# The call's two numbers loaded by a transfer of their own, TensorE's two attention paths in the other order, and three smaller moves of work to ScalarE

## The chip, the cores and the metric

The kernel runs on one core of a Trainium2 chip. The time is device microseconds (us) of one launch; the profile adds, for one execution, when each engine (PE = TensorE, DVE = VectorE, ACT = ScalarE, POOL = GpSimd, SP = the engine that mostly issues transfers) worked and what it waited for.

## The reference, cut to what matters

Attention over 2 batches, 8 heads, 768 positions of width 64, with a window; then a routed layer of 8 experts; then a mixing layer. All in float32.

```python
keep = (pos[None, :] < n_global) | ((rel >= 0) & (rel < n_local))      # n_global = 8, n_local = 96
scores = scale * q @ k.T - slopes * dist
a = softmax(where(keep, scores, -1e9));   x = (a @ v)                   # (2, 768, 512)
e = argmax(x @ w_gate), or the expert of the token before where sigmoid(x @ w_local) >= 0.5
x = softmax(x @ w_gate)[e] * (relu(x @ w1[e]) @ w2[e])
theta = x @ w_theta
u = x + w_tok_r @ (x * cos(theta)) + w_tok_i @ (x * sin(theta))
out = u + relu(u @ w_ch)
```

`n_global` and `n_local` are inputs. They decide at run time which of two attention paths is taken: `windows` (the keys of two tiles of 128 are enough) or `whole_rows` (all 768). With 8 and 96 it is `windows`.

## The kernel before, in words

Each engine has a program of its own, written out by hand; semaphores order them, and instructions of one engine run in the order written.

**Start.** SP and ACT issue the first transfers. `cst` is a table of constants; its first part (321 KB, columns `numbers`, `key_near`, `rel_near`) comes first on SP's queue and holds the two numbers. ACT issues one transfer, the keys of head 0. POOL (L586 to L598) waits for the table, turns the numbers into floats, and works out in seven small steps the flag `is_banded`: L597 writes the flag's inverse and lifts `s_path` to 1, L598 the flag itself and lifts it to 2. DVE builds `levels` (the bias of a window) from the same table, and then splits keys and queries of head 0 into a high part and a low part (`k_lo`, `q_lo`, L881). PE meanwhile multiplies zeros (`blank`; `keep_running(36, 5)` in L1243, so 36 products, each two records in the trace), which keeps it busy. Then it waits for `s_path` 2, reads the flag and branches. Its program has `windows` first and `whole_rows` behind it, so that it runs on into `windows` and has to jump over `whole_rows` at its end. `whole_rows` is written out for 48 pairs (some 1,800 products on PE). ACT has the same order; DVE already has `whole_rows` (short there, a loop) first, and waits for `s_path` 1 alone.

**Attention.** 48 pairs g (head h = g // 6, query tile i = g % 6) in rounds r of two. In round r:

- PE: the scores of pairs 2r+2 and 2r+3 (L1255; 128 columns where i is 0, else 256), the products with v of the pairs that `values_at(r)` names (L1317), `turn_back` of a group of three pairs (L1280), and the transposes of pairs 2r and 2r+1 (L1300).
- DVE: `bias` of 2r+2 and 2r+3 (L959, scores plus levels and the row's minimum), the copy of a finished group's result for odd groups (`second_half`, `outT[:, 1]`, L890), copies of transposed probabilities (L947, L949, L940), and `normalise` of a group (L895, L897, L907, L914, and L923, which adds `part` to `lg`, all three of its operands in SBUF).
- ACT: the exponentials of 2r+2 and 2r+3 (L688), the copy of a finished group for even groups (`first_half`, `outT[:, 0]`, L681), the copy of 2r+1's transposed probabilities (L696) unless r is a multiple of 3, and `keys_high(h)`, the high part of the keys of a head to come (L671). A head takes three rounds. `keys_high(r // 3 + 2)` stands at the end of round r where r % 3 is 1.
- POOL, for each head 1 to 7: `q_hi` (L606), `q_lo` (L609), then, once ACT's `keys_high` is there, `k_lo` (L483, two instructions), then the levels of the head after (L615). PE's scores of pair 6h wait for `k_lo` of head h.

PE's values of pairs 3, 4, 5 of a head go to the bank that the even group's copy `outT[:, 0]` clears, so they wait for it (`s_ot0`). Group 15 is the last; its copy `outT[:, 1]` is made by DVE (`second_half(15)`), and PE's `turn_back(15)` waits for that.

**Routing.** Small DVE steps and small PE products in turn (L1039 to L1093) work out for each token an expert tile and a place in it. PE's first is L1368. `at_place` (12 tiles of 128x128, one for each 128 tokens) holds in each row a token's code where the column is the token's place; DVE writes all 12 (L1095), and PE multiplies each with `in_tile` as it comes (L1393). The sum plus `NO_TOKEN` is `token_at`, the list of rows that POOL gathers (L625). PE then multiplies zeros, `keep_running(11, 4)` (L1395), turns the gathered rows (L1401) and begins with the expert tiles.

**Experts and mixing.** 16 expert tiles of 13.0 us each, PE without a gap (119.4 to 328 us), then the mixing layer to the end. Nothing of the change stands there.

Of the kernel before, what the change touches and what calls it, by code (L numbers as in the profile page):

```python
# [35 lines left out]
TOKENS = B * S  # L36
MAP = SLOT_TILES + 1
HALF = S // 2
REL = S + (QT - 1) * P
# [23 lines left out]
_WIDTHS = [("numbers", 2), ("key_near", WINDOW), ("rel_near", NARROW.stop - NARROW.start), ("ident", P), ("before", P), ("ones", P), ("first", NT), ("erev", NT * E), ("starts", E * NT),  # L63
           ("carry", E * NT), ("place", P), ("token", NT), ("tile", NT * MAP)]
COL, _at = {}, 0
# [6 lines left out]
def constants():  # L72
    t = np.zeros((P, NCONST), np.float32)
    p = np.arange(P)[:, None]
    def put(name, a):
        t[:, COL[name][0]:COL[name][1]] = a

    rel = p - np.arange(REL)[None] + (QT - 1) * P
    rel = np.where(rel >= 0, rel * FIRST_SLOPE, BIG)
    put("rel_near", rel[:, NARROW])  # L80
    put("key_near", np.arange(WINDOW)[None])
    put("ident", np.eye(P))
    put("before", p < np.arange(P)[None])
    put("ones", 1.0)
    first = np.zeros((P, NT))
    first[0, ::QT] = 1.0
    put("first", first)
    put("erev", np.tile(E - np.arange(E), NT)[None])
    put("starts", np.tile(np.where(np.arange(NT) > 0, np.arange(NT) * P, -1), E)[None])
    put("carry", np.tile(np.arange(NT) > 0, E)[None])  # L90
    put("place", np.arange(P)[None])
    put("token", p + np.arange(NT)[None] * P - NO_TOKEN)
    put("tile", np.tile(np.arange(MAP), NT)[None])
    return t, np.concatenate([rel, np.broadcast_to(np.arange(S)[None], (P, S))], axis=1).astype(np.float32)
# [93 lines left out]
def program(nc, q2, kx, vx, w_gates, w_experts, w_theta, w_tok_rT, w_tok_iT, w_ch,  # L188
# [5 lines left out]
    with ExitStack() as ctx:  # L194
# [19 lines left out]
        s_blank = sem("blank")  # L214
        s_table_in = sem("table_in")
        s_rest_in = sem("rest_in")
        s_ot0 = sem("ot0")
# [25 lines left out]
        s_in_tile = sem("in_tile")  # L243
        s_at_place = sem("at_place")
        s_g_act = sem("g_act")
        s_g_dve = sem("g_dve")
# [72 lines left out]
        nloc_f = sb("nloc_f", [P, 2])  # L319
        nloc_p = sb("nloc_p", [P, 2])  # L320
        tiny_s = sb("tiny_s", [P, GROUP * B])
        wg = sb("wg", [P, H, TURNED])
# [58 lines left out]
        home = sb("home", [P, 2, NT])  # L381
        at_place = sb("at_place", [P, NT, P], F32R)
        in_tile = sb("in_tile", [P, NT, MAP], F32R)
        end_routing = cursor[0]
# [197 lines left out]
        def _(pool):  # L582
            pool.memset(one[:], 1.0).then_inc(s_one, 1)

            reach, most, least = (reach_f[:, j:j + 1] for j in range(3))
            pool.wait_ge(s_table_in, 16)  # L586
            pool.tensor_copy(nloc_p[:], con("numbers").bitcast(I32)).then_inc(s_flag, 1)
            pool.wait_ge(s_flag, 1)
# [73 lines left out]
        @block.scalar  # L662
        def _(act):
            act.dma_start(k_raw[:, 0, :], kx[0]).then_inc(k_in[0], 16)

# [25 lines left out]
            def windows():  # L691
# [18 lines left out]
                for r in range(PAIRS // 2):  # L710
                    for g in (2 * r + 2, 2 * r + 3):
                        if g < PAIRS:
                            exponentials(g)
                    if r % 3 == 2:
                        first_half(2 * (r // 3))
                    if not both_by_vector(r):
                        turned(2 * r + 1)
                    if r % 3 == 1 and r // 3 + 2 < H:
                        keys_high(r // 3 + 2)

            def whole_rows():
# [15 lines left out]
            act.wait_ge(s_g_dve, 1)  # L737
            act.activation(gate_f[:], gate_e[:], ACT.Exp).then_inc(s_g_act, 1)
            def hidden(t):
                for half, (done, high) in enumerate(((s_m_h0, s_m_r0), (s_m_h1, s_m_r1))):  # L740
# [99 lines left out]
        def _(dve):  # L840
# [94 lines left out]
            def windows():  # L935
# [29 lines left out]
                for r in range(ROUNDS):  # L965
# [3 lines left out]
                    if r % 3 == 0 and r:  # L969
                        if r // 3 <= H:  # L970
                            second_half(2 * (r // 3) - 1)
# [64 lines left out]
            def along(a, inner):  # L1036
# [56 lines left out]
                              ALU.is_equal).then_inc(s_in_tile, 1)  # L1093
            for n in range(NT):
                dve.tensor_scalar(at_place[:, n, :], con("place"), place[:, n:n + 1], con("token")[:, n:n + 1],  # L1095
                                  ALU.is_equal, ALU.mult).then_inc(s_at_place, 1)
# [5 lines left out]
            dve.wait_ge(s_inverse, 1)  # L1102
            dve.tensor_scalar(token_at[:, 1:], ps[:, 3, 0:MAP], float(NO_TOKEN), None, ALU.add).then_inc(s_map, 1)

# [131 lines left out]
        def _(pe):  # L1236
# [5 lines left out]
            pe.wait_ge(s_blank, 1)  # L1242
            keep_running(36, 5)  # L1243

# [39 lines left out]
            def windows():  # L1284
# [21 lines left out]
                def values(g):  # L1306
# [14 lines left out]
                    last.then_inc(s_av, 1)  # L1321

                scores_of(0)
                scores_of(1)
# [38 lines left out]

            either(pe, which_path(pe), windows, whole_rows)

# [25 lines left out]
            for n in range(NT):  # L1391
                pe.wait_ge(s_at_place, n + 1)
                last = pe.matmul(ps[:, 3, 0:MAP], at_place[:, n, :], in_tile[:, n, :], start=(n == 0), stop=(n == NT - 1))  # L1393
# [183 lines left out]
```

## Time and profile before

| | |
|---|---|
| median of 3 runs | 512.64 us (512.34 to 512.86) |
| the profiled execution | 513.58 us, of which the span in the trace is 510.7 us |
| PE busy | 492.2 us of the span (96%) |
| DVE, ACT, POOL busy | 275.1, 205.5, 101.9 us |
| attention (PE's first scores to its last `turn_back`) | 11.3 to 99.2 us |
| routing | 99.2 to 119.4 us |
| granted TensorE clock | 0.50 between 104.4 and 118.0 us, else 1.00 |

A line of the timeline has the start in us, the duration in us, the engine, the line of the kernel, the operation with what it writes and reads, the number of instructions merged in it, and in brackets how long the engine was idle before and who released it.

### The profile page before, as it was taken

The numbers are of one execution on the slowest core, as the hardware profiler recorded it, in microseconds if no ns is written. First come the engines' busy times: TensorE is split into PE (matmuls) and PEld (weight loads), VectorE is DVE, ScalarE is ACT, GpSimd is POOL, SyncE is SP. The second block draws the span as 40 slices with busy tenths as digits, with TensorE's granted clock in tenths as the row PEclk, the third lists the DMA queues.
The fourth block names the chain that finished last, engine by engine and source line by source line (L and its number), as shares of the span: only waits on it lengthen the run. The fifth ranks groups of instructions, "written<-read, shape, count | busy, mean of one in ns | idle before, by whom it ended". The sixth has DMA issues, their size and how long they took to land.

```text
span 510.7 us, 9337 instructions
## 1 busy us (share of the span) xinstructions
PE 492.2 (96%) x3356; PEld 430.5 (84%) x3356; DVE 275.1 (54%) x642; ACT 205.5 (40%) x422; POOL 101.9 (20%) x113
## 2 busy tenths in 40 slices
PE   9899999759999999999999999999999999999997
PEld 8788888549999999999999999877888878888885
DVE  5688888774115141424423421778877675444243
ACT  4978887312114141414414454645553242222010
POOL 3998680011111111111111111000000000000000
PEclk9999999958999999999999999999999999999999
DMA  8645318623949283838947301050000000000012
GB/s 334 237 150 198 124 53 332 239 64 114 390 165 349 103 331 116 313 129 309 377 192 285 115 24 41 24 207 0 2 1 0 1 0 22 21 22 21 22 62 82
DMA packets 20696, 71.14 MB, mean 139 GB/s; under 512 B 2734, under 2 KB 5806, under 8 KB 16432
## 3 DMA queue, kind: packets, MB, share of 16 engines
q1 hardware_dynamic: 17872, 63.88, 33.2%
q0 software_dynamic: 2640, 6.30, 3.5%
q8 instruction: 23, 0.38, 0.3%
q10 hardware_dynamic: 144, 0.44, 0.2%
q14 instruction: 17, 0.14, 0.1%
HBM read 62.49 MB, written 10.49 MB: 143 GB/s over the span
## 4 chain that ended last, share of the span: by engine, by line
PE 84%; DVE 10%; issue 4%; ACT 2%; DVEq 0%; ACTq 0%
PE ps L1385 44%; PE ps L1414 22%; PE ps L1240 4%; PE ps L1317 3%; PE ps L1280 3%; PE ps L1300 2%; PE ps L1255 2%; PE ps L1401 1%; PE ps L1489 1%; PE ps L1450 1%; DVE raw L959 1%; ACT z_hi L810 1%; DVE z L1158 1%; DVE x_tok L1190 1%; DVE z_lo L1135 1%
## 5 line engine op out<-in xcount | busy, mean ns | idle before, releaser
L1414 PEld LDWEIGHTS ps<-xT,w_sb 128*128 128x128 f32 x1024 | 116.7, 192 | 1.8 <-DVE xT L1130 0.6
L1414 PE MATMUL ps<-xT,w_sb 128*128 128x128 f32 x1024 | 117.0, 275 | 0.4 <-DVE xT L1130 0.4
L1116 DVE SCALAR_TENSOR_TENSOR hT_lo<-ps,hT_hi 128x512 fp32r<-128x512 f32 x32 | 22.1, 690 | 98.1 <-ACT hT_hi L743 98.0
L1125 DVE TENSOR_TENSOR w_lo<-w_sb,w_hi 128x1024 fp32r<-128x1024 f32 x32 | 37.0, 1220 | 38.9 <-ACT w_hi L773 38.9
L688 ACT ACTIVATE prob<-raw,row_min 128x256 f32<-128x256 f32 (+1 forms) x96 | 45.9, 480 | 14.5 <-DVE row_min L959 14.5
L1385 PE MATMUL ps<-w_hi,hT_hi 128*128 128x512 f32 x128 | 51.2, 400 | 0.0
L1385 PE MATMUL ps<-w_lo,hT_hi 128*128 128x512 f32 x128 | 49.9, 390 | 0.0
L1385 PE MATMUL ps<-w_hi,hT_lo 128*128 128x512 f32 x128 | 49.9, 390 | 0.0
L743 ACT ACTIVATE hT_hi<-ps 128x512 fp32r<-128x512 f32 x32 | 19.1, 597 | 72.5 <-PE ps L1414 72.5
L749 ACT COPY yout<-ps 128x512 f32<-128x512 f32 x16 | 9.4, 587 | 71.1 <-PE ps L1385 71.1
L773 ACT CAST w_hi<-w_sb 128x1024 fp32r<-128x1024 f32 x32 | 31.1, 1044 | 12.5 <-DVE first_tile L1101 12.5
L959 DVE CUSTOM_DVE_ANT_0 raw<-ps,levels 128x256 f32<-128x256 f32 (+1 forms) x96 | 32.6, 394 | 2.6 <-PE ps L1255 2.6
L643 POOL DMA_INDIRECT y_rows<-yout,rows_out x16 | 16.4, 1026 | 77.5 <-ACT yout L749 77.5
L1385 PE MATMUL ps<-z_hi,wtr_hi 128*128 128x512 f32 x72 | 29.0, 403 | 0.0
L1317 PE MATMUL ps<-probT,v_sb 128*64 128x128 f32 x352 | 25.7, 281 | 3.3 <-ACT outT L681 2.0
L1385 PE MATMUL ps<-z_hi,wti_hi 128*128 128x512 f32 x72 | 28.3, 393 | 0.0
L1385 PEld LDWEIGHTS ps<-w_hi,hT_lo 128*128 128x128 f32 x128 | 24.0, 188 | 5.0
L1385 PE MATMUL ps<-z_hi,wtr_lo 128*128 128x512 f32 x72 | 28.1, 391 | 0.0
L1385 PE MATMUL ps<-z_hi,wti_lo 128*128 128x512 f32 x72 | 28.0, 389 | 0.0
L1385 PE MATMUL ps<-z_lo,wti_hi 128*128 128x512 f32 x72 | 28.0, 389 | 0.0
L1385 PE MATMUL ps<-z_lo,wtr_hi 128*128 128x512 f32 x72 | 28.0, 389 | 0.0
L1385 PEld LDWEIGHTS ps<-w_lo,hT_hi 128*128 128x128 f32 x128 | 24.1, 188 | 4.5
(178 smaller groups left out, 945.1 us busy)
## 6 DMA issues: line engine op xcount, KB each, us to landing
w_sb<-in_w_experts SPq DMA_DIRECT2D x32, 1024.0 KB, 7.9
v_sb<-in_vx SPq DMA_DIRECT2D x8, 640.0 KB, 4.1
q_raw<-in_q SPq DMA_DIRECT2D x8, 384.0 KB, 5.4
x_tok<-y_rows SPq DMA_DIRECT2D x12, 256.0 KB, 4.5
out_x<-o_sb SPq DMA_DIRECT2D x12, 256.0 KB, 2.0
k_raw<-in_kx SPq DMA_DIRECT2D x7, 432.0 KB, 4.7
x_rows<-x_tok SPq DMA_DIRECT2D x2, 1152.0 KB, 11.1
wtr<-in_w_tok_rT SPq DMA_DIRECT2D x6, 384.0 KB
```

The lines of the kernel that those rows point to most:

```text
L643: pool.indirect_dma_start(y_rows, bass.IndirectOffsetOnAxis(ap=rows_out[:], axis=0), yout[:], None, bounds_check=last_row, oob_is_err=Fals ...
L688: act.activation(where, of, ACT.Exp, bias=row_min[:, m:m + 1], scale=-1.0, accum_out=den[:, h % 2 if w < S else 0, i, b:b + 1]).then_inc(s ...
L743: act.activation(hT_hi[:, 4 * half:4 * half + 4, :], ps[:, 1 + half, :].rearrange("p (c q) -> p c q", c=4), ACT.Relu).then_inc(high, 1)
L773: act.copy(w2_hi_quarter(q), quarter(w_sb, par, q)).then_inc(s_w2_hi, 1)
L959: dve.tensor_tensor_reduce(raw[:, g % 4, b * WINDOW:b * WINDOW + w], ps[:, 2 * (g % 2) + b, 0:w], levels[:, h, min(i, 1), 0:w], -DH ** -0. ...
L1116: dve.scalar_tensor_tensor(hT_lo[:, part, :], ps[:, 1 + half, :].rearrange("p (c q) -> p c q", c=4), 0.0, hT_hi[:, part, :].bitcast(F32), ...
L1125: dve.tensor_tensor(quarter(w_lo, par, q), quarter(w_sb, par, q), w2_hi_quarter(q).bitcast(F32), ALU.subtract).then_inc(s_w2_lo, 1)
L1240: pe.matmul(ps[:, bank, 0:P], blank[:], blank[:], start=True, stop=True)
L1280: last = pe.matmul(ps[:, back_bank(q), j * TURNED:(j + 1) * TURNED], outT[:, q % 2, j * P:(j + 1) * P], wg[:, q // 2, :], start=True, stop ...
L1317: last = pe.matmul(ps[b * DH:(b + 1) * DH, 6, (i % GROUP) * P:(i % GROUP + 1) * P], v_sb[:, h % 2, b, block, :], probT[:, home, b * WINDOW ...
L1385: last = pe.matmul(bank, a, b, start=(start and j == 0 and m == 0), stop=(stop and j == count - 1 and m == 2))
L1414: last = pe.matmul(ps[:, 1 + half, f * P:(f + 1) * P], w_sb[:, par, c // 2, j:j + P], xT[:, c, :], start=(c == 0), stop=(c == DC - 1))
```

## The change

1. The two numbers come by a transfer of their own, 128 rows of two words, into a new tile `numbers_p`. ACT issues it ahead of the keys of head 0. POOL waits for it in place of the table. DVE still takes the numbers from the table.
2. PE waits for `s_path` 1 and reads the flag's inverse; its program has `whole_rows` first and `windows` behind it. The zeros ahead of the branch are 20 products in place of 36, and 6 new ones stand at the head of `windows`.
3. ACT's `keys_high(r // 3 + 2)` stands in rounds with r % 3 == 2 in place of r % 3 == 1.
4. ACT copies the last group's `outT[:, 1]` at the end of its `windows`, and DVE no longer does.
5. Of the 12 tiles `at_place`, ACT makes the last three, in two steps each (`Abs`, then `Relu`), DVE the first nine. A new column group `from_end` has the codes with the other sign, and `token_at` is `NO_TOKEN` less the sum.

```diff
+BY_SCALAR = 3
+    put("from_end", NO_TOKEN - p - np.arange(NT)[None] * P)
...
-            pool.wait_ge(s_table_in, 16)
-            pool.tensor_copy(nloc_p[:], con("numbers").bitcast(I32)).then_inc(s_flag, 1)
+            pool.wait_ge(s_numbers_in, 16)
+            pool.tensor_copy(nloc_p[:], numbers_p[:].bitcast(I32)).then_inc(s_flag, 1)
...
         def _(act):
+            act.dma_start(numbers_p[:], consts[:, 0:2]).then_inc(s_numbers_in, 16)
             act.dma_start(k_raw[:, 0, :], kx[0]).then_inc(k_in[0], 16)
...
-                    if r % 3 == 1 and r // 3 + 2 < H:
+                    if r % 3 == 2 and r // 3 + 2 < H:
                         keys_high(r // 3 + 2)
+
+                act.wait_ge(s_av, PAIRS)
+                act.wait_ge(s_back, LAST - 1)
+                act.copy(outT[:, 1, :], ps[:, 6, 0:GROUP * P]).then_inc(s_ot1, 1)
...
+            act.wait_ge(s_in_tile, 1)
+            for j in range(BY_SCALAR):
+                n = NT - BY_SCALAR + j
+                act.activation(distance[:, j, :], con("place"), ACT.Abs, bias=home[:, 0, n:n + 1],
+                               scale=-1.0).then_inc(s_distance, 1)
+                act.wait_ge(s_distance, j + 1)
+                act.activation(at_place[:, n, :], distance[:, j, :], ACT.Relu, bias=con("from_end")[:, n:n + 1],
+                               scale=con("token")[:, n:n + 1]).then_inc(s_at_place_act, 1)
...
-                        if r // 3 <= H:
+                        if r // 3 < H:
                             second_half(2 * (r // 3) - 1)
...
-            for n in range(NT):
-                dve.tensor_scalar(at_place[:, n, :], con("place"), place[:, n:n + 1], con("token")[:, n:n + 1],
+            for n in range(NT - BY_SCALAR):
+                dve.tensor_scalar(at_place[:, n, :], con("place"), place[:, n:n + 1], con("from_end")[:, n:n + 1],
                                   ALU.is_equal, ALU.mult).then_inc(s_at_place, 1)
...
-            dve.tensor_scalar(token_at[:, 1:], ps[:, 3, 0:MAP], float(NO_TOKEN), None, ALU.add).then_inc(s_map, 1)
+            dve.tensor_scalar(token_at[:, 1:], ps[:, 3, 0:MAP], -1.0, float(NO_TOKEN), ALU.mult, ALU.add).then_inc(s_map, 1)
...
-            keep_running(36, 5)
+            keep_running(20, 5)
...
+                keep_running(6, 5)
                 scores_of(0)
                 scores_of(1)
...
-            either(pe, which_path(pe), windows, whole_rows)
+            pe.wait_ge(s_path, 1)
+            with pe.If(pe.value_load(is_banded[0:1, 1:2], min_val=0, max_val=1)):
+                whole_rows()
+            with pe.Else():
+                windows()
...
-                pe.wait_ge(s_at_place, n + 1)
+                if n < NT - BY_SCALAR:
+                    pe.wait_ge(s_at_place, n + 1)
+                else:
+                    pe.wait_ge(s_at_place_act, n - NT + BY_SCALAR + 1)
```

## Rows read from the trace of the kernel before

**Rows 1.** The timeline of the start, 0 to 14 us.
```profile
0.71 0.41 ACTq L664 DMA_DIRECT2D k_raw<-in_kx  x1
...
1.04 10.37 PE L1240 MATMUL ps<-blank 128*128 128x128 f32 x72 [1.04 <-DVE blank L850]
...
5.19 0.19 POOL L587 CAST nloc_p<-cst 128x2 f32<-128x2 int32 x1 [4.38 <-DMA cst<-in_consts]
...
7.82 0.31 POOL L597 TENSOR_SCALAR is_banded<-reach_f 128x1 int32<-128x1 f32 x1
...
9.86 0.95 DVE L881 TENSOR_TENSOR q_lo<-q_raw,q_hi 128x768 fp32r<-128x768 f32 x1
...
12.23 1.60 PE L1240 MATMUL ps<-blank 128*128 128x128 f32 x12
```

**Rows 2.** The page: transfers by issue, last number us from issue to landing.
```profile
out_x<-o_sb SPq DMA_DIRECT2D x12, 256.0 KB, 2.0
k_raw<-in_kx ACTq DMA_DIRECT2D x1, 432.0 KB, 4.6
```

**Rows 3.** The timeline of head 0's last rounds and the first scores of head 2.
```profile
19.65 1.56 ACT L671 CAST k_hi<-k_raw 128x1344 fp32r<-128x1344 f32 x2
...
22.89 0.46 ACT L681 COPY outT<-ps 128x384 f32<-128x384 f32 x1
...
23.49 1.53 PE L1317 MATMUL ps<-probT,v_sb 128*64 128x128 f32 x24 [1.52 <-ACT outT L681]
...
29.29 0.33 PE L1255 MATMUL ps<-k_hi,q_hi 64*128 64x128 f32 x2
```

**Rows 4.** The timeline of a later head, 50 to 60 us.
```profile
50.52 0.33 PE L1255 MATMUL ps<-k_hi,q_hi 64*128 64x128 f32 x2
...
52.75 3.61 POOL L483 TENSOR_TENSOR k_lo<-k_raw,k_hi 128x1344 fp32r<-128x1344 f32 x2 [1.65 <-ACT k_hi L671]
...
54.70 0.58 ACT L696 COPY probT<-ps 128x512 f32<-128x512 f32 x1
...
56.33 1.50 POOL L615 TENSOR_SCALAR levels<-levels 128x512 f32<-128x512 f32 x1
...
58.35 1.47 POOL L606 TENSOR_TENSOR q_hi<-q_raw,one 128x768 fp32r<-128x768 f32 x1 [0.53 <-PE ps L1255]
```

**Rows 5.** The timeline: L923 in four rounds, and POOL's q_lo beside the first.
```profile
29.59 1.83 POOL L609 TENSOR_TENSOR q_lo<-q_raw,q_hi 128x768 fp32r<-128x768 f32 x1
...
30.64 0.85 DVE L923 TENSOR_TENSOR lg<-lg,part 128x54 f32<-128x54 f32 x1
...
51.87 0.20 DVE L923 TENSOR_TENSOR lg<-lg,part 128x54 f32<-128x54 f32 x1
...
55.24 0.64 DVE L923 TENSOR_TENSOR lg<-lg,part 128x54 f32<-128x54 f32 x1
...
62.47 0.21 DVE L923 TENSOR_TENSOR lg<-lg,part 128x54 f32<-128x54 f32 x1
```

**Rows 6.** The timeline from the last group to PE's first routing product.
```profile
97.42 0.56 DVE L890 COPY outT<-ps 128x384 f32<-128x384 f32 x1
97.43 1.73 PE L1280 MATMUL ps<-wg,outT 128*128 128x146 f32 x12
...
99.78 0.40 ACT L735 CAST exact_c<-cst 128x256 fp32r<-128x256 f32 x1 [3.24 <-issue]
...
101.05 0.17 DVE L1046 TENSOR_TENSOR gate_m<-gate_m 128x12 f32<-128x12 f32 x1
...
101.76 0.39 PE L1368 MATMUL ps<-cst,gate_m 128*12 128x128 f32 x2 [2.60 <-DVE gate_m L1046]
```

**Rows 7.** The timeline of the end of the routing.
```profile
109.46 3.16 DVE L1095 TENSOR_SCALAR at_place<-cst,home 128x128 fp32r<-128x128 f32 x12
...
109.95 3.11 PE L1393 MATMUL ps<-in_tile,at_place 128*128 128x20 f32 x12 [3.63 <-DVE at_place L1095]
```

**Rows 8.** Stretch, us, busy us (count) of PE, PEld, DVE, ACT, POOL; PEclk, DMA share, GB/s.
```profile
112.90:117.50 4.60, 4.60 (x22) 4.60 (x23) 1.27 (x7) 3.88 (x4) 1.24 (x1) 0.50 0.22 64
```

More of the change, by code:

```diff
@@ L63 @@
 _WIDTHS = [("numbers", 2), ("key_near", WINDOW), ("rel_near", NARROW.stop - NARROW.start), ("ident", P), ("before", P), ("ones", P), ("first", NT), ("erev", NT * E), ("starts", E * NT),
-           ("carry", E * NT), ("place", P), ("token", NT), ("tile", NT * MAP)]
+           ("carry", E * NT), ("place", P), ("token", NT), ("from_end", NT), ("tile", NT * MAP)]
 COL, _at = {}, 0
@@ L215, in program @@
         s_table_in = sem("table_in")
+        s_numbers_in = sem("numbers_in")
         s_rest_in = sem("rest_in")
@@ L244, in program @@
         s_at_place = sem("at_place")
+        s_distance = sem("distance")
+        s_at_place_act = sem("at_place_act")
         s_g_act = sem("g_act")
@@ L320, in program @@
         nloc_p = sb("nloc_p", [P, 2])
+        numbers_p = sb("numbers_p", [P, 2])
         tiny_s = sb("tiny_s", [P, GROUP * B])
@@ L382, in program @@
         at_place = sb("at_place", [P, NT, P], F32R)
+        distance = sb("distance", [P, BY_SCALAR, P])
         in_tile = sb("in_tile", [P, NT, MAP], F32R)
```

## The prediction

> **What bounds the kernel now.** I read the page first: PE is busy 96% of the span, so an edit is worth only what it takes out of a place where PE waits, or where PE works at half clock. From 119.4 us on PE runs without a gap and the change adds nothing there, so everything is decided before. Then I read the chain of waits and the timeline of three stretches. At the start [rows 1] PE multiplies zeros from 1.04 to 11.4 us, and its first scores follow at once; the last thing they need, DVE's `q_lo`, is there at 9.86 + 0.95 = 10.81 us. PE is late by 0.5 us, through its own zeros. In head 0 [rows 3] PE stands 1.52 us at 23.49, until ACT has copied `outT`; ACT was late because `keys_high(2)` took 1.56 us ahead of the exponentials that stand before that copy. In the later heads [rows 4, 5] PE waits only in tenths of a us; a head takes 10.6 us (L923 at 51.87 and 62.47). At the end of the attention [rows 6] DVE's `gate_m` is complete at 101.05 + 0.17 = 101.22, and PE starts its product at 101.76, 0.54 us later, with nothing else to wait for. In the routing [rows 7] PE takes each `at_place` tile as DVE delivers it, 12 in 3.16 us, and then multiplies zeros at clock 0.50, the lower of its two levels, 1.2 GHz [rows 8].
>
> **The start: nothing gained.** ACT issues the numbers at 0.71. I have no row for a transfer of 1 KB: the quickest large ones land after 2.0 us, the keys on ACT's own queue after 4.6 [rows 2]. I take 2.4, near the lower end since it moves next to nothing, so it lands at 3.1 (2.7 to 5.3). POOL's chain from L587's start to L597's end is 8.13 - 5.19 = 2.94 us, so `s_path` is 1 at 6.1 (5.7 to 8.3) in place of 8.13. PE has been sent its 20 zeros by then. Now it must jump over `whole_rows`. Such a jump stands in the trace at the attention's end: the last thing that PE waits for there is `outT`, at 97.42 + 0.56 = 97.98, and its first product behind the jump starts at 101.76, 3.8 us later; ACT is idle 3.24 us at its own jump [rows 6]. With 3.8, PE is in `windows` at 9.9 (9.0 to 12.1). Six products take 1.5 us (12 records, 1.60 with the tail [rows 1]), and the scores start at 11.4 (10.9 to 13.6) against 11.4 before. I take 0; the bounds are a gain of 0.5, where `q_lo` ends last, and a loss of 2.2. The Trainium skill (Runtime: NRT & Kernel Launch, "Instruction fetch mechanics") says that a taken branch whose target is outside the two loaded pages of the program has to fetch the page first; the trace agrees with its 3.8 and 3.24 us. By that rule alone the new order takes a fetch from the end and puts one at the start, where it costs nothing if it is over by 9.4.
>
> ACT's extra issue (0.41 us) makes the first keys later by as much; their user, DVE's `k_lo`, stands behind the building of `levels` on DVE, right ahead of `q_lo` at 9.86 [rows 1], and that work covers it. If the cover were gone, the price would be those 0.4 us at most, and PE's start at 11.4 has 0.5 of room over `q_lo`.
>
> **keys_high a round later: three effects.** (a) Head 0. Without it ACT's exponentials start about 1.4 us earlier (they then wait for DVE for 0.1), `outT` is complete at 21.95 in place of 23.35, PE is free at 21.97, and its wait of 1.52 is gone but for 0.1: a gain of 1.4. `keys_high(2)` now comes behind `outT` and a copy of 0.58, at 22.5 to 24.1; POOL's `k_lo` takes 3.61 from there, to 27.7; PE's scores of head 2 need it at 29.29 - 1.4 = 27.9. It just fits.
>
> (b) POOL against DVE. L923 takes 0.20 us at 51.87 and 62.47, when POOL stands still, but 0.85 at 30.64, and it ends at 31.49, as POOL's `q_lo` does at 31.42; at 55.24, under `k_lo`, it takes 0.64 [rows 4, 5]. So DVE's L923, with both inputs in SBUF, is held until POOL's running instruction ends. The hold of 0.43 recurs in each of four heads and lies on DVE's way to the copies that PE waits for. The change moves `k_lo` of a head from 52.75 to behind L696 and `keys_high`, 55.3 + 1.6 = 56.9, so to 60.5; levels (1.50) to 62.0, `q_hi` (1.47) to 63.5, `q_lo` (1.83) to 65.3. The L923 of 55.24 + 10.6 = 65.8 is then free, but that of 62.47 falls into `q_hi` and is held to 63.5, by 0.8. Some of that goes into DVE's next wait for PE, which I can't price. I bound a head by -0.4 (only the old hold goes) and +0.4 (only the new one counts), and take 0.1 of gain for each of five heads: 0.5.
>
> The Trainium skill (SBUF — State Buffer, "Who interferes with whom") states that a DVE instruction with two SBUF inputs contends with a GpSimd instruction that reads SBUF, for the whole instruction. The trace agrees for L609 and L483 (0.85 and 0.64 us against 0.20). By that rule `q_hi` holds it as well, which no row here shows.
>
> (c) The same hold in head 1. L923 at 30.64 moves to 29.2. POOL has finished `k_lo` at 27.7 and levels at 29.2, and is in `q_hi` to 30.7. Before, L923 ended at 31.49, that is 30.1 in the new time. So it ends 0.6 later, and it stands ahead of the bias, the exponentials and the `outT` for which PE waits at 34.1. A loss of 0.6; bounds 0.6 of loss and, if `q_hi` holds nothing, 0.6 of gain.
>
> **The last outT by ACT: nothing.** 0.46 [rows 3] in place of 0.56, but PE multiplies group 14 first: of the 12 records of 1.73 us from 97.43 the first six run to 98.4, and the copy was there at 97.98. DVE's next step waits for that product too. ACT's own jump starts later by 1.4 (97.4 in place of 99.78 - 3.24 - 0.58 = 96.0), so `exact_c` and the exponential behind it come at 101.2 in place of 99.78; both are asked for behind two more exchanges between PE and DVE that start at 101.76, so they have some 4 us.
>
> **The end jump: 0.45.** PE runs on from `windows` into the routing, so its first product starts some 0.1 behind DVE, not 0.54, and DVE's next step waits for nothing else.
>
> **at_place: 0.15.** DVE's nine tiles end 3 x 0.26 = 0.8 earlier. ACT's six steps: each at most 0.40 (L735 has twice the columns), with waits 0.05, so 2.7 from 109.6 to 112.3. But PE at 1.2 GHz needs 4.60 / 22 = 0.21 us for one product [rows 8]. It has the ninth at 111.9 and does the last at 112.55, against 109.95 + 3.11 - 0.38 = 112.68: a gain of 0.15 (0 to 0.4). `first_tile` comes 0.8 earlier and hides behind the zeros. The gather hides behind the zeros' 4.6 us as before, since both follow the last product.
>
> **The sum.** 0 + 1.4 - 0.6 + 0.5 + 0 + 0.45 + 0.15 = 1.9 us, from the profiled execution: span 510.7 to 508.8. That execution took 513.58, 2.9 outside the span and 0.9 over the median; taken off the median it gives 512.64 - 1.9 = 510.7.
>
> **Rivals.**
>
> - *q_hi holds nothing*, or the old hold is worth more than the new one: then (c) is +0.6 and (b) up to 4 x 0.43 = 1.7; the sum is 4.3, 508.3 us. For it: rows of L923 under POOL show `q_lo` and `k_lo` alone. Chance 0.14.
> - *The wait only moves*: `k_lo` becomes what PE waits for. The way round is PE's scores at 50.52 to `keys_high` at 55.3, 4.8 us, plus 1.6 and 3.61, 10.0 in all, against 10.6 a head. At 0.5 to 1 us less slack than I read, or with (a) missing by half, the sum is 0 to 1: about 512.2. Chance 0.15.
> - *Slower, by PE's start*. PE stands from about 7.5 to 9.9. In the routing it stood similarly and its clock fell to 0.50. If it falls here, the six products take 12 x 0.21 = 2.5 in place of 1.5, and some 4 us of attention work at half clock cost another 2: a loss of 3 against 1.9, 513.8. It decides if over 1.9 us are lost, so if PE starts its scores behind 13.3 or works cold for more than 2 us of them. Against it: PE idled 2.6 us at 99.2 with no fall until 104.4. Chance 0.09.
> - *ACT loads a table* for `Abs`: the trace loads none between `Exp` and `Relu`, and none between `Sin` and `Abs`, but has no `Abs` behind `Exp`. At 1.28 us, which each of its two loads takes, ACT is ready at 113.6, 1.0 later than PE asks, and the sum is 0.8: 511.9. Chance 0.02. The Trainium skill (ScalarE: Activation LUTs, "Table sets: the hidden batching unit") lists abs in every set.
>
> **Numbers.** A measurement of this kernel can tell about 0.2%, 1.0 us, from no change. The forecast (509.6 to 511.6) has 0.60. Faster than 511.6 are the forecast, the first rival and a bit of the second: 0.77. Same: 0.14. Slower: 0.09. The range 508.6 to 512.4 leaves out most of the slow rival and the end of the first.
>
> **What would show it.** PE's L1317 at 22 us without a wait; no idle time before L1368; PE's first scores at 11.4 and the idle time before the six zeros; L923's durations in the two rounds of a head, 0.20 where they were 0.64 and up to 1 where they were 0.20; `k_lo`'s end against PE's first scores of a head; nine L1095. I am wrong if PE waits for `k_lo`, if `s_path` comes late, or if the period of a head moves by over 0.3.

## The result, and the profile after

The changed kernel takes 522.92 us (median of 4 executions, 522.68 to 524.38) against 512.75 us for the kernel before on the same chip (4 executions, 512.34 to 513.44). The ratio is 1.0198, with a 95% interval from 1.0177 to 1.0218. I had forecast 510.7. The profiled execution took 523.0 us with a span of 521.2, against 510.7, so 10.5 us have to be found.

**The start** holds nearly all of them. From the timeline of the changed kernel, 0 to 24 us, to be read beside [rows 1]:

```profile
1.04 7.52 PE L1262 MATMUL ps<-blank 128*128 128x128 f32 x40 [1.04 <-DVE blank L872]
...
3.79 0.17 DVE L879 CAST nloc_f<-cst 128x2 f32<-128x2 int32 x1 [2.56 <-DMA cst<-in_consts]
...
4.01 0.19 POOL L594 CAST nloc_p<-numbers_p 128x2 f32<-128x2 int32 x1 [3.20 <-DMA numbers_p<-in_consts]
...
6.85 0.19 POOL L604 TENSOR_SCALAR is_banded<-reach_f 128x1 int32<-128x1 f32 x1
...
14.16 2.93 PE L1262 MATMUL ps<-blank 128*128 128x128 f32 x12 [5.60 <-issue]
...
17.02 0.38 PE L1277 MATMUL ps<-k_hi,q_hi 64*128 64x128 f32 x2
...
20.08 0.32 PE L1277 MATMUL ps<-k_lo,q_hi 64*128 64x128 f32 x1 [2.45 <-issue]
...
20.83 2.93 PE L1262 MATMUL ps<-blank 128*128 128x128 f32 x12
...
23.69 0.52 PE L1277 MATMUL ps<-k_hi,q_hi 64*128 64x256 f32 x2
```

And the same kernel by stretch (columns as in [rows 8]):

```profile
8.50:14.10 5.60, 0.06 (x1) 0.00 (x0) 2.33 (x4) 1.39 (x2) 3.04 (x2) 0.97 1.03 412
14.10:17.10 3.00, 2.94 (x14) 2.71 (x14) 0.00 (x0) 0.00 (x0) 3.00 (x2) 0.50 1.01 407
17.10:20.00 2.90, 0.53 (x5) 0.38 (x5) 0.00 (x0) 0.00 (x0) 2.21 (x3) 0.99 0.70 214
20.00:24.00 4.00, 3.92 (x21) 3.47 (x23) 1.27 (x8) 1.86 (x8) 0.00 (x0) 0.57 0.39 151
```

The flag that PE reads is written at 6.85 + 0.19 = 7.04 us, 1.1 earlier than before. The numbers' own transfer didn't win that: the table with the same two numbers is there at 3.79, 0.22 us ahead of it (before: 5.16). In all ten kernels with the new transfer the table comes at 3.5 to 3.8, in all four without it at 5.0 to 5.2. So what brought both forward came with this part of the change; it may be that ACT now issues the large transfer of the keys 0.46 us later, but no run tries that alone. PE's 20 zeros end at 8.56. It then stands for 5.60 us, and the releaser is "issue": nothing that the profile shows holds it. `windows` begins at 14.16, 7.1 us after the flag. The clock fell meanwhile from 1.00 to 0.50, so the six products of zeros take 2.93 us in place of 1.60. Five records into the first scores PE stands for another 2.45 us, again with "issue", in the middle of a pair whose operands have long been there. The zeros that follow take 2.93 us again. The scores of pair 2 start at 23.69, against 13.76 before: 9.93 us late. The DMA engines are full (1.03 and 1.01, over 400 GB/s) until 17 us.

**Head 0** gave what was asked of it. The timeline around its end, beside [rows 3]:

```profile
31.49 0.47 ACT L689 COPY outT<-ps 128x384 f32<-128x384 f32 x1
...
32.09 1.53 PE L1339 MATMUL ps<-probT,v_sb 128*64 128x128 f32 x24
...
32.32 1.58 ACT L679 CAST k_hi<-k_raw 128x1344 fp32r<-128x1344 f32 x2
```

The wait of 1.52 is gone. From pair 2's scores to this row are 8.40 us, against 23.49 - 13.76 = 9.73: a gain of 1.33.

**The later heads** are longer. The timeline of one, beside [rows 4, 5]:

```profile
50.10 1.48 POOL L613 TENSOR_TENSOR q_hi<-q_raw,one 128x768 fp32r<-128x768 f32 x1
50.33 1.32 DVE L945 TENSOR_TENSOR lg<-lg,part 128x54 f32<-128x54 f32 x1
...
53.67 0.46 ACT L689 COPY outT<-ps 128x384 f32<-128x384 f32 x1
...
54.26 1.53 PE L1339 MATMUL ps<-probT,v_sb 128*64 128x128 f32 x24 [0.83 <-ACT outT L689]
...
54.35 0.20 DVE L945 TENSOR_TENSOR lg<-lg,part 128x54 f32<-128x54 f32 x1
...
56.15 3.63 POOL L490 TENSOR_TENSOR k_lo<-k_raw,k_hi 128x1344 fp32r<-128x1344 f32 x2 [2.66 <-ACT k_hi L679]
```

L945 is the addition that was L923. It starts 0.23 us after POOL's `q_hi` and ends with it: 1.32 us for work of 0.20. PE waits 0.83 us for the copy that stands behind it. The rows of 24 products with v, one a head, stand at 32.09, 43.18, 54.26, 65.35, 76.43, 87.51, 97.59 and 106.85 (before: 23.49, 34.11, 44.34, 54.95, 65.54, 76.14, 86.58 and 95.85). Heads 1 to 6 take 65.50 us against 63.09: 2.41 lost. The last takes 9.26 against 9.27.

**The end of the attention**, beside [rows 6]:

```profile
108.43 0.48 ACT L731 COPY outT<-ps 128x384 f32<-128x384 f32 x1 [0.89 <-PE ps L1339]
108.43 1.73 PE L1302 MATMUL ps<-wg,outT 128*128 128x146 f32 x12
...
111.19 0.40 ACT L747 CAST exact_c<-cst 128x256 fp32r<-128x256 f32 x1 [2.28 <-issue]
...
112.06 0.17 DVE L1068 TENSOR_TENSOR gate_m<-gate_m 128x12 f32<-128x12 f32 x1
...
112.29 0.39 PE L1395 MATMUL ps<-cst,gate_m 128*12 128x128 f32 x2 [2.12 <-DVE gate_m L1068]
```

PE starts 0.06 us behind DVE's 112.23, where it was 0.54. From the last row of 24 products to here are 5.44 us against 5.91. With the last head's 0.01 that is a gain of 0.48. It isn't a fixed sum: in the nine kernels that keep PE's old order PE starts 0.1 to 1.1 us behind `gate_m`.

**The end of the routing**, beside [rows 7]:

```profile
119.98 2.39 DVE L1117 TENSOR_SCALAR at_place<-cst,home 128x128 fp32r<-128x128 f32 x9
120.10 0.40 ACT L755 ACTIVATE distance<-cst,home 128x128 f32<-128x128 f32 x1 [8.32 <-DVE in_tile L1114]
...
120.47 2.99 PE L1423 MATMUL ps<-in_tile,at_place 128*128 128x20 f32 x12 [3.62 <-DVE at_place L1117]
120.53 0.49 ACT L758 ACTIVATE at_place<-distance,cst 128x128 fp32r<-128x128 f32 x1
...
127.72 0.66 PE L1431 MATMUL ps<-cst,xin 128*128 128x128 f32 x4 [0.24 <-DMA xin<-x_rows,token_at]
129.25 1.94 PE L1444 MATMUL ps<-xT,w_sb 128*128 128x128 f32 x15 [0.43 <-DVE xT L1152]
```

The 12 products take 2.99 in place of 3.11, a gain of 0.13 with what stands before them. From there to the expert tiles another 0.52 is gained. Before, PE's last products of zeros still ran when the gathered rows were there; now the clock is back before the zeros are done, they take 4.2 us in place of 5.0, and PE waits 0.24 for the gather. That is luck and not the change: the cold stretch is 13.65 us long in both kernels, but begins 0.45 us behind the first routing product in place of 2.63. The kernel with all but the three small parts undone takes 5.04 for these zeros, the one with PE's part alone 4.55. The expert tiles and the mixing layer take 521.2 - 129.25 = 391.95 us against 510.7 - 119.37 = 391.33: 0.6 lost, a little in each tile.

| Part | Forecast | Measured |
|---|---|---|
| the start, to pair 2's scores | 0 | 9.93 lost |
| head 0 | 1.4 gained | 1.33 gained |
| heads 1 to 6 | 0.1 lost | 2.41 lost |
| the end jump | 0.45 gained | 0.48 gained |
| at_place | 0.15 gained | 0.13 gained |
| zeros after it | 0 | 0.52 gained |
| expert tiles to the end | 0 | 0.6 lost |
| sum | 1.9 gained | 10.5 lost |

### The profile page after: what moved, and what is told of

Same layout as the page of the kernel before. It is cut to its first block, busy times and chain, and to the rows that moved or that the text cites. A ratio compares the mean times of both kernels' runs of the same rounds, so it can differ in the third digit from the quotient of the medians.

```text
span 521.2 us, 9300 instructions
## 1 busy us (share of the span) xinstructions
PE 493.7 (95%) x3336; PEld 431.1 (83%) x3336; DVE 276.4 (53%) x638; ACT 207.5 (40%) x429; POOL 101.9 (20%) x113
## 3 DMA queue, kind: packets, MB, share of 16 engines
HBM read 62.49 MB, written 10.49 MB: 140 GB/s over the span
## 4 chain that ended last, share of the span: by engine, by line
PE 86%; DVE 6%; issue 4%; ACT 2%; DMA 1%; SPq 0%; POOLq 0%; DVEq 0%; ACTq 0%
PE ps L1412 43%; PE ps L1444 22%; PE ps L1339 4%; PE ps L1277 4%; PE ps L1322 4%; PE ps L1262 3%; PE ps L1302 3%; PE ps L1431 1%; PE ps L1519 1%; PE ps L1480 1%; ACT z_hi L832 1%; DMA x_rows<-x_tok 1%; DMA xin<-x_rows,token_at 1%; DVE z L1180 1%; ACT prob L696 1%
## 5 line engine op out<-in xcount | busy, mean ns | idle before, releaser
L490 POOL TENSOR_TENSOR k_lo<-k_raw,k_hi 128x1344 fp32r<-128x1344 f32 (+1 forms) x14 | 25.3, 1829 | 17.1 <-ACT k_hi L679 17.1
```

Source lines behind the costliest of these rows:

```text
L490: last = eng.tensor_tensor(low, whole, high.bitcast(F32), ALU.subtract)
```

## Experiments

Each was compared with the kernel before on its own chip. "Changed" is the changed kernel.

### TensorE's part undone, alone and with keys_high

The first takes the changed kernel and gives PE its old order back; the third gives `keys_high` its old round as well; the second gives back `keys_high` alone.

```diff
-            keep_running(20, 5)
+            keep_running(36, 5)
...
-                keep_running(6, 5)
                 scores_of(0)
...
-            pe.wait_ge(s_path, 1)
-            with pe.If(pe.value_load(is_banded[0:1, 1:2], min_val=0, max_val=1)):
-                whole_rows()
-            with pe.Else():
-                windows()
+            either(pe, which_path(pe), windows, whole_rows)
```

```diff
-                    if r % 3 == 2 and r // 3 + 2 < H:
+                    if r % 3 == 1 and r // 3 + 2 < H:
```

> The changed kernel with TensorE's part alone undone: windows first again, 36 zeros ahead, none at its head, the wait for the second count. Theory A (the jump at the start costs 9.9 us: PE waits for code, and its clock falls meanwhile): PE's first scores at about 11.3 us, the idle time of 0.5 before the first routing product is back, median 522.9 - 9.9 + 0.5 = 513.5, with heads still 11.1 us long. Rival (the start is late for the numbers' transfer or POOL): first scores stay far behind 11.4, median above 518.

> The changed kernel with keys_high back in rounds with r % 3 == 1. Theory B (keys_high late gives 1.3 us in head 0 and costs 2.4 us over the later heads, because L945 is held by POOL's q_hi for 1.1 us a head): heads of 10.6 us again, L945 at most 0.65 to 0.85 us, the wait of 1.5 us in head 0 back, median 522.9 - 2.4 + 1.3 = 521.8. Rival (the heads are longer for another reason, such as where TensorE's code now lies): heads stay at 11.1 us and the median goes up by 1.3 to 524.2.

> The changed kernel with TensorE's part and keys_high both undone: what is left is the numbers' own transfer, ACT's copy of the last outT and ACT's share of at_place. If the parts add up, it is the kernel before less 0.1 us for at_place: 513.2 against 513.3, within 0.2%. If one of these three costs or gives something that I have not seen, it is off by more than 1 us.

| Kernel | Time | Before | Ratio (95%) | Pair 2's scores | A later head |
|---|---|---|---|---|---|
| PE's order back | 514.11 | 513.29 | 1.0024 (1.0014 to 1.0035) | 13.72 | 11.08 |
| keys_high back | 521.64 | 513.29 | 1.0166 (1.0147 to 1.0184) | 22.71 | 10.6 |
| both back | 513.35 | 513.33 | 1.0002 (0.9989 to 1.0015) | 13.83 | 10.6 |

So the whole loss at the start is PE's part: with its order back, pair 2's scores are at 13.72. The length of a head goes with `keys_high` alone, and with it goes head 0's wait, which returns as 1.52 us at 32.82 where keys_high is back. Either way round `keys_high` is worth a little less than nothing: 514.11 with it late, 513.35 without, and 522.92 against 521.64 in the other order. Not all of these two differences is its doing: where it is back under the new order, the start happens to be 0.98 us quicker (22.71), and PE's jump at the end of the attention costs 1.12 us in the profile of the first kernel and 0.83 in that of the third. Late, it costs 2.3 to 2.4 us over heads 1 to 6 and gives 1.5 to 1.7 in head 0, so the net loss is 0.7 to 0.9. The three small parts together change nothing that can be measured.

### TensorE's part alone, on the kernel before

The same diff the other way round, on the kernel before.

> The kernel before with TensorE's edit alone: whole-rows path first in its program, 20 zeros ahead of the branch and 6 at the head of the windows path. The flag is done at 8.13 us as before, since the numbers still come with the table. If the load of the start's transfers and the code loading behind the branch are what costs: PE's windows start about 7.1 us behind the flag, at 15.2, the second wait for code and the slow clock come again, pair 2's scores are 10 to 11 us late, the end jump gives back 0.5, and the time is 522 to 523.5. If the separate numbers and ACT's early transfer have a part in the delay (a later branch meets quieter transfers): windows within 5.5 us of the flag, 519 to 521.

522.26 us against 513.63, ratio 1.0175 (1.0149 to 1.0201). From its timeline:

```profile
7.81 0.31 POOL L597 TENSOR_SCALAR is_banded<-reach_f 128x1 int32<-128x1 f32 x1
...
15.48 2.93 PE L1240 MATMUL ps<-blank 128*128 128x128 f32 x12 [8.14 <-issue]
...
20.57 0.47 PE L1255 MATMUL ps<-k_lo,q_hi 64*128 64x128 f32 x1 [1.34 <-issue]
```

`windows` starts 15.48 - 8.12 = 7.4 us behind the flag, and the second stop is there as well. The clock is at 0.50 from 11.18 to 24.83 us without a break, and pair 2's scores start at 24.58. The delay doesn't need the separate numbers.

### Why the jump takes 7 us

Two kernels vary what lies around it. One has 40 zeros ahead of the branch in place of 20. The other keeps three transfers of the start (2.3 MB: v of head 0, `wg`, `far`) back until the first scores are done:

```diff
+                if h == 0:
+                    sp.wait_ge(s_scores, 1)
                 wait(sp, s_av, QT * (h - 1))
...
+                    sp.wait_ge(s_scores, 1)
                     sp.dma_start(wg[:], w_gates.rearrange("p (h c) -> p h c", h=H)).then_inc(s_wg_in, 16)
```

> The changed kernel with 40 zeros ahead of the branch in place of 20, so that PE multiplies until about 12 us. Theory A1 (the wait for code is the larger part of the 9.9 us, the clock some 2 to 3 us of it): the clock stays at 1.00 up to the six zeros, they take 1.5 us in place of 2.9, and the first scores start between 15.5 and 17.5 (17.0 now), depending on how much later the longer queue of zeros lets the branch be read; total within 2 us of 522.9. Rival A2 (the fallen clock is most of it): total below 519.

> The changed kernel with SP's transfers of v of head 0, of the gate weights and of the far table issued only after PE's first scores. Theory A3 (the jump takes 7.1 us at the start and 3.8 at the end of the attention because the code's transfer stands among the start's large transfers): PE is in windows 3.5 to 5 us after the flag, at about 11 in place of 14.2, the second stall of 2.5 us is shorter than 1.5, total 3 to 5 us less than 522.9 unless v comes late. Rival (the time to get the code does not depend on the other transfers): PE still comes 7 us after the flag.

With 40 zeros: 522.16 us, one execution. Its stretches:

```profile
8.50:14.30 5.80, 3.16 (x29) 2.97 (x27) 1.86 (x4) 0.92 (x2) 3.72 (x3) 1.00 1.02 414
14.30:16.50 2.20, 0.00 (x0) 0.00 (x0) 0.00 (x0) 0.00 (x0) 2.20 (x1) 0.50 1.01 402
```

The zeros end at 11.66, and `windows` starts at 16.58, 4.9 us behind them. PE is idle and its clock at 0.50 from 14.3 on. More zeros don't cover the jump, they push it: PE's instructions run in order, and the branch stands behind all 40. I had expected the clock to stay up; it didn't. There is no second stop here, so that pair 2's scores, at 22.58, are still 1.1 earlier than in the changed kernel.

With the transfers later: 518.59 us, one execution. From its timeline:

```profile
6.62 0.19 POOL L607 TENSOR_SCALAR is_banded<-reach_f 128x1 int32<-128x1 f32 x1
...
11.35 1.60 PE L1265 MATMUL ps<-blank 128*128 128x128 f32 x12 [2.71 <-issue]
...
14.79 0.33 PE L1280 MATMUL ps<-k_lo,q_hi 64*128 64x128 f32 x1 [1.36 <-issue]
...
26.23 1.47 POOL L616 TENSOR_TENSOR q_hi<-q_raw,one 128x768 fp32r<-128x768 f32 x1 [7.17 <-DMA q_raw<-in_q]
...
33.30 0.33 PE L1280 MATMUL ps<-k_hi,q_hi 64*128 64x128 f32 x2 [2.03 <-POOL k_lo L490]
```

And by stretch:

```profile
8.50:11.30 2.80, 0.14 (x2) 0.00 (x0) 2.04 (x4) 1.10 (x2) 0.61 (x1) 1.00 0.05 15
11.30:14.80 3.50, 2.09 (x19) 1.83 (x19) 0.00 (x0) 0.00 (x0) 3.42 (x3) 1.00 0.02 5
```

Here the jump takes 11.35 - 6.81 = 4.5 us, the clock stays at 1.00, the zeros take 1.60, the second stop is 1.36 in place of 2.45, and pair 2's scores are at 16.98 in place of 23.69. Of these 6.7 us 2.0 are lost again at 33.3, where the delayed queue brings `q_raw` late, and the clock is at 0.50 from 34.4 to 37.8 behind that wait: head 1 takes 13.71 us in place of 11.09. So the load on the transfers is what makes the jump long: 4.5 us here, against 7.0 to 7.4 in the three kernels with 20 zeros and the transfers as they were.

The trace has a DMA queue for instructions (q8) that shows where the time lies. The changed kernel has one transfer on it between 7 and 14 us (count, MB, share of the 16 engines):

```profile
q8 instruction: 1, 0.02, 1.0%
```

One transfer of about 1.1 us stands in each jump, and PE starts 1.46 to 1.48 us after its end in all four kernels: it ends at 12.68 and PE starts at 14.16 (changed), 14.01 and 15.48 (PE's part alone), 15.10 and 16.58 (40 zeros), 9.89 and 11.35 (transfers later). It is its start that moves: 4.6 and 4.8 us behind the flag with the transfers at 1.0 of their engines, 1.9 us where most of them are held back. The second stop has such a transfer as well (17.53 to 18.60 in the changed kernel). The Trainium skill (Runtime: NRT & Kernel Launch, "Instruction fetch mechanics") says that the code comes by a DMA queue that the engine's sequencer drives itself. The trace agrees in that instructions have a queue of their own; who drives it no run here shows.

### Does q_hi's hold make the heads longer?

There are two ways to take the addition out from under POOL. The first puts `part` into PSUM, so that the addition has one operand less in SBUF, and puts the addition ahead of the step `x_tok`. One kernel has that on top of PE's order back, a second has it on the kernel before.

```diff
-                dve.tensor_tensor(part[:, half, :].rearrange("p (i b e) -> p i b e", i=GROUP, b=B),
+                dve.tensor_tensor(part_ps.rearrange("p (i b e) -> p i b e", i=GROUP, b=B),
...
+                add_logits(q, half)
                 if q < LAST - 1:
                     rows_of_x(half, back_bank(q), slice(h * DH, (h + 1) * DH))
-                add_logits(q, half)
```

> TensorE's part undone, keys_high late, and the array part put into PSUM beside what turn_back writes, with the addition to lg ahead of x_tok: the addition then has one input in SBUF. Theory B (POOL holds DVE's instruction with two SBUF inputs, and the longer heads come from that alone): each addition takes about 0.2 us, heads of 10.1 to 10.3 us, the gain of 1.5 us in head 0 stays; against e1_pe_order_back (514.1) 5 to 6 us less, 508.5 to 509.5. Rival B2 (the heads are long since keys_high now stands ahead of work that PE needs, whatever DVE does): additions of 0.2 us, but heads near 11.1 and a time near 514.

> The kernel before with part in PSUM and nothing else. Theory B: the hold of 0.43 us a head goes, heads of 10.2 to 10.4 us in place of 10.6, the wait of 1.5 us in head 0 stays: 1.2 to 2.5 us less than before. Rival B2: no change, as TensorE bounds the heads.

The first takes 511.82 us against 513.33, ratio 0.9970 (0.9959 to 0.9982), the second 513.37, ratio 1.0001 (0.9987 to 1.0015). Both miss what I expected, 508.5 to 509.5 and a gain of 1.2 to 2.5. All additions take 0.21 in both, so the hold is gone, and the heads of the first fall from 11.08 to 10.55. They don't get to the 10.1 to 10.3 that I expected, and those of the second hardly move (10.55 for 10.6). The timeline of the first tells why:

```profile
29.88 0.98 PE L1304 MATMUL ps<-wg,outT 128*128 128x146 f32 x6 [0.30 <-DVE x_tok L938]
```

PE overwrites the bank that `x_tok` reads, and my reordering made `x_tok` later. This wait of 0.3 comes six times, once a head, and the kernel before has none of it between 24 and 86 us. The edit carried a cost of its own, and 10.55 less 0.30 would lie in the range that I expected.

The other way leaves DVE alone and makes POOL wait: `q_hi` starts only when DVE's addition of that round is done. With it, `k_lo` behind its round's addition, on the kernel before and on this one.

```diff
                 wait(pool, s_scores, QT * (h - 1))
+                wait(pool, s_sum, 2 * (h - 3) + 2 if h > 2 else 0)
                 pool.tensor_tensor(q_hi[:, r, :], q_raw[:, r, :], one[:, 0:1].to_broadcast([P, S]),
                                    ALU.mult).then_inc(s_q_hi, 1)
```

```diff
                 pool.wait_ge(s_k_hi, h + 1)
+                wait(pool, s_sum, 2 * (h - 3) + 3 if h > 2 else 0)
                 keys_low(pool, h)
```

> The changed kernel with TensorE's order and its 36 zeros as before (514.1 us), and one wait more: POOL starts q_hi of a head (from head 3) only when DVE's lg add of that round is done, so nothing of POOL runs when the add of the rounds with r % 3 = 1 starts. The order of DVE's work stays, unlike in the run that put the add ahead of x_tok. If POOL's q_hi holding that add is the whole of the 0.5 us a head: the adds take 0.20 in both rounds, a head takes 10.1 to 10.5 us in place of 11.08, the 1.4 us of head 0 stay, and the time is 509.5 to 511.5. The rival, that a head is slow because keys_high stands in the round with r % 3 = 2 on ACT or because k_lo comes late: heads stay at 10.9 or more, 513 to 514.5. A third way: q_hi now pushes k_lo or q_lo late, which would show as PE waiting for them at the first scores of a head; heads 10.6 to 11, about 512.5.

> The kernel before with one wait more: POOL starts k_lo of a head (from head 3) only when DVE's lg add of the round with r % 3 = 2 is done. It takes away the old hold of 0.43 us that my prediction counted on, without any other edit. If the hold lies on the way to what PE waits for: 5 heads by 0.1 to 0.4 us, so 0.5 to 2 us faster, 510.8 to 512.3 with the add at 0.20. If DVE has slack there, or k_lo (later by about 1 us) becomes what PE waits for: heads 10.6 as before or longer, 512.5 to 513.5.

> The run with q_hi behind the add, and k_lo behind the add of its own round as well. In the changed order k_lo comes later than that add anyway, so the second wait should do nothing: the same as that run within 0.3 us. If it is slower, k_lo or its place does matter in the changed order.

The first: 509.66 us (4 executions, 509.51 to 510.19) against 513.63, ratio 0.9927 (0.9908 to 0.9947), faster than either kernel. Its timeline:

```profile
49.72 0.21 DVE L946 TENSOR_TENSOR lg<-lg,part 128x54 f32<-128x54 f32 x1
...
50.10 1.47 POOL L614 TENSOR_TENSOR q_hi<-q_raw,one 128x768 fp32r<-128x768 f32 x1 [1.05 <-DVE lg L946]
51.65 1.83 POOL L617 TENSOR_TENSOR q_lo<-q_raw,q_hi 128x768 fp32r<-128x768 f32 x1
...
52.64 1.53 PE L1340 MATMUL ps<-probT,v_sb 128*64 128x128 f32 x24
...
53.09 0.46 DVE L946 TENSOR_TENSOR lg<-lg,part 128x54 f32<-128x54 f32 x1
```

The addition takes 0.21, PE no longer waits ahead of its 24 products, and a head takes 10.42. What is left is 0.26 of hold under `q_lo`, which ends at 53.48.

With both waits: 510.32 us (509.59 to 511.19), ratio 0.9941 (0.9920 to 0.9962), heads 10.42 and additions as in the kernel with one. I expected the same time within 0.3 us; the medians lie 0.66 apart, so that was missed. Their intervals overlap, and neither heads nor additions differ, so nothing shows that the second wait does anything; where the 0.66 lies wasn't followed up.

The kernel before with `k_lo` behind the addition missed both expectations: 516.55 us, the ratio over all ten executions 1.0034 (1.0003 to 1.0066). Eight of its ten executions took 516.1 to 517.9, the other two 510.87 and 511.64. The profiled one is of the eight:

```profile
52.63 1.81 POOL L609 TENSOR_TENSOR q_lo<-q_raw,q_hi 128x768 fp32r<-128x768 f32 x1
...
52.76 1.76 DVE L924 TENSOR_TENSOR lg<-lg,part 128x54 f32<-128x54 f32 x1
...
57.12 1.53 PE L1318 MATMUL ps<-probT,v_sb 128*64 128x128 f32 x24 [0.83 <-ACT outT L682]
...
57.57 3.63 POOL L483 TENSOR_TENSOR k_lo<-k_raw,k_hi 128x1344 fp32r<-128x1344 f32 x2 [3.13 <-DVE lg L924]
```

`k_lo` waits 3.13, and what follows it on POOL comes later, so `q_lo` now starts 0.13 ahead of the other addition and holds it for all of its 1.8 us. Heads take 11.5. What the two quick executions did can't be said without a trace of one; that POOL missed the addition in them is a guess.

One more kernel has PE's order back and `keys_high` late only in head 0, to keep that gain without the price of the later heads:

```diff
-                    if r % 3 == 2 and r // 3 + 2 < H:
+                    if r % 3 == (2 if r < 3 else 1) and r // 3 + 2 < H:
```

> TensorE's part undone, keys_high of head 2 late (round 2), all later ones where they were. Theory B: the gain of 1.3 to 1.5 us in head 0 stays and the later heads are of 10.6 us again, the first of them longer by up to 0.6: 511.3 to 512.3. Rival: the gain of head 0 is given back in head 1 (POOL's k_lo of head 2 comes as late as before, with the two keys_high close together), time as before, 513.3.

513.9 us, ratio 1.0006 (0.9990 to 1.0023). Its timeline:

```profile
32.33 3.57 POOL L490 TENSOR_TENSOR k_lo<-k_raw,k_hi 128x1344 fp32r<-128x1344 f32 x2
...
33.23 2.19 DVE L945 TENSOR_TENSOR lg<-lg,part 128x54 f32<-128x54 f32 x1
```

Head 0 keeps its gain. Then POOL has two heads' work close together, and heads 1 and 2 take 11.07 and 11.95 us with additions of 1.31 and 2.19. The gain is given back, as the rival in the expectation had it.

Put side by side, the two additions of a head and the head's length:

| Kernel | Additions, sum in us | A later head, us |
|---|---|---|
| queries wait (509.66) | 0.21 + 0.46 = 0.67 | 10.42 |
| before | 0.20 + 0.64 = 0.84 | 10.6 |
| changed | 1.32 + 0.20 = 1.52 | 11.08 |
| before, keys wait (profiled) | 1.76 + 0.21 = 1.97 | 11.52 |

From row to row the length of a head follows the hold, at 0.7 to 1.1 us for each us of it. Head 6 of the changed kernel, whose two additions are free (0.42 together), takes 10.08. The two kernels with `part` in PSUM stand off this line, by their wait for `x_tok`.

## Why the prediction was wrong

**The start: this step failed.** It said that nothing is gained or lost, with at most 2.2 of loss. Measured are 9.93 us, made up so:

- The flag: written at 7.04, not 6.1. The transfer of 1 KB landed 3.2 us after its issue, not 2.4. Within my bounds; 0.9 of the loss.
- The jump: 7.1 us, not 3.8. This is the term that broke the sum, 3.3 more. I took it from the attention's end [rows 6]. There the transfers were quiet (DMA share 0.07 from 97.98 to 101.76); here they ran full, and the code comes by a transfer. My upper bound for the start varied only the flag and left the 3.8 as it stood.
- A second wait for code, 2.45 us, which the sum didn't have at all.
- The clock: twice 2.93 in place of 1.60, so 2.7 us.
- The rest, 0.5, is scores at the lower clock.

The rival "slower, by PE's start" had the mechanism: PE stands, its clock falls, the zeros and the work behind them run cold. Its 3 us for the cold work is close to what was measured (2.7 + 0.5); it had no more than that since it took over the jump of 3.8 and had no second stop. It also has PE standing from about 7.5, where the 20 zeros ended at 8.56: up to 6.9 us they ran at half pace (27 records in 5.86 us, then 15 in 1.66). The kernel before shows the same up to 5.4 us (20 records in 4.36 us, then 33 in 3.40), though the table ahead of the prediction, as the view, has the clock at 1.00 there. The trace had the warning: before, the stretch from 8.5 to 14.1 us has a DMA share of 1.04, and nothing in my argument asked what that does to a fetch. The rule of the Trainium skill on taken branches that I quoted there (Runtime: NRT & Kernel Launch, "Instruction fetch mechanics") was right, as the instruction transfer in each jump shows; I concluded from it that the fetch "costs nothing if it is over by 9.4", and that condition wasn't met.

**ACT's extra issue: right.** The keys of head 0 landed 4.9 us after their issue, and `q_lo` was complete at 10.49, earlier than before.

**(a) Head 0: right**, 1.33 for 1.4. `k_lo` of head 2 came in time.

**(b) and (c), POOL against DVE: the mechanism was right, the size wrong.** I wrote that `q_hi` might hold the addition by 0.8, and that some of it would vanish in DVE's next wait. It is held by 1.1, since `q_hi` starts right behind `levels` and 0.23 ahead of the addition, and little vanishes. I priced each later head at 0.1 of gain, bounded at 0.4 either way; heads 3 to 5 lost 0.48 to 0.49 each, more than the bound: this second term of the sum was mis-sized. Head 1 lost 0.47, for which (c) had 0.6, head 2 lost 0.85, and head 6, in which POOL meets no addition (0.21 in both), gained 0.36. Together 2.41 for 0.1. The old hold was real too, as the kernel with waiting queries shows (0.18 less hold, 0.18 less head).

**k_lo becomes what PE waits for: did not happen.** PE waits for it in none of heads 1 to 7. ACT loads no table for `Abs` either.

**The end: right.** The last `outT` cost nothing, the jump gave 0.48 for 0.45 and `at_place` 0.13 for 0.15. That the first hit so well is in part luck, since the old order's delay varies from 0.1 to 1.1 us. Not in the sum were 0.52 gained in the zeros behind it and 0.6 lost in the expert tiles. The latter belongs to the three small parts: from the first expert product to the end all ten profiles of kernels with these parts show 391.9 to 392.0 us, and all four without them 391.3 to 391.4, whatever PE's order and `keys_high` are. Which of the three does it, and how, stays open; it wasn't tried.

## What to carry to other kernels

The price of a jump in an engine's program isn't a constant: take it from a place with the same load on the transfers, and put first the path that is taken where the engine is the bottleneck and the transfers are full. When a change makes GpSimd's work come earlier or later, write down for each VectorE instruction with its operands in SBUF what GpSimd runs at that moment, since the whole queue shifts and not only the instruction moved. The cheap cure is a wait on GpSimd behind the VectorE instruction, and it too has to be followed to what it makes late.

## What the runs showed of the hardware

- In the jump at the start TensorE begins 1.46 to 1.48 us after its instruction transfer of 1.1 us has ended. That transfer starts 1.9 us behind the flag with the DMA engines mostly idle from 8.5 us on, and 4.6 to 4.8 us with them full.
- After such a jump a second wait for code follows within a few products: 2.45 us (changed), 2.10 (keys_high back), 1.34 (PE's part alone), 1.36 (transfers later). With 40 zeros ahead there was none.
- TensorE's granted clock fell from 1.00 to 0.50 in pauses of 5.60 us (changed), 4.92 (40 zeros) and 8.14 (PE's part alone) at the start, and not in one of 2.71 us (transfers later), though in that kernel it fell at 34.4 us, 1.1 behind a pause of 2.03. In the changed kernel it came back at 17.16, while the first scores ran, and fell again at 20.58, behind the stop of 2.45; with PE's part alone it stayed down to 24.83.
- The addition on VectorE, whose operands are all in SBUF, ends 0.07 to 0.08 us behind GpSimd's running instruction, whichever it is (`k_lo` is two, the first of 3.0 us): 1.32 us under `q_hi`, 1.76 under `q_lo`, 2.19 under `k_lo`, against 0.20 alone.
- One program can have two timings: the kernel whose `k_lo` waits took 516.1 to 517.9 us in eight executions and 510.9 and 511.6 in two, on one chip.
